# The first attention block in double steps, with each engine's order given by period

**Profile.** How to read it: one execution, slowest core, us unless ns; L and a number is a source line. 1 busy time by engine, 2 the same in 40 slices (tenths; PEclk the granted TensorE clock), 3 DMA queues, 4 the chain that set the end, 5 groups by cost and what they waited for, 6 DMA issues and landing times.

```text
span 628.9 us, 9110 instructions
## 1 busy us (share of the span) xinstructions
PE 610.3 (97%) x3048; PEld 488.3 (78%) x3048; DVE 424.7 (68%) x680; ACT 312.2 (50%) x668; POOL 289.0 (46%) x236
## 2 busy tenths in 40 slices
PE   4979999999999999999999999999999999999996
PEld 2557777777887777888888888888888888888884
DVE  5765556553565556455544489888869888599885
ACT  4663343342343433331111278766587677587662
POOL 4772557000000000003444488886758766487772
PEclk9999999999999999999999999999999999999998
DMA  6772152120011100021232310000010000100001
GB/s 211 224 265 72 66 188 102 41 80 18 6 58 45 52 17 20 14 68 67 94 95 87 95 34 0 1 2 0 1 67 0 0 0 0 67 1 1 1 1 70
DMA packets 24981, 35.06 MB, mean 56 GB/s; under 512 B 1904, under 2 KB 16496, under 8 KB 24944
## 3 DMA queue, kind: packets, MB, share of 16 engines
q1 hardware_dynamic: 24944, 34.61, 16.9%
HBM read 31.45 MB, written 3.15 MB: 55 GB/s over the span
## 4 chain that ended last, share of the span: by engine, by line
PE 91%; DVE 1%; POOL 1%; issue 0%; ACT 0%; POOLq 0%; DVEq 0%; ACTq 0%
PE ps_h L627 31%; PE ps_y L660 21%; PE ps_y L662 20%; PE ps_o L627 5%; PE ps_s L627 5%; PE ps_o L598 3%; PE ps_w L572 3%; PE ps_o L585 2%; PE ps_h L558 1%; PE ps_o L545 0%; POOL numer L1298 0%; POOL denom L1296 0%; POOL numer L1301 0%; ACT denom L822 0%; DVE g L1071 0%
## 5 line engine op out<-in xcount | busy, mean ns | idle before, releaser
L627 PE MATMUL ps_h<-xy_hi,win_hi 128*128 (+1 forms) x280 | 111.9, 400 | 0.0
L1289 POOL TENSOR_TENSOR win_lo<-stage,win_hi 128x1024 fp32r<-128x1024 f32 x8 | 19.2, 2406 | 198.9 <-DVE win_hi L1063 198.9
L627 PE MATMUL ps_h<-xy_lo,win_hi 128*128 (+1 forms) x280 | 109.3, 390 | 0.0
L627 PE MATMUL ps_h<-xy_hi,win_lo 128*128 (+1 forms) x280 | 109.1, 390 | 0.0
L1087 DVE RECIPROCAL ps_h<-denom 128x512 f32<-128x512 f32 x24 | 80.6, 3360 | 17.1 <-POOL denom L1296 16.6
L1296 POOL TENSOR_TENSOR denom<-denom,q_abs 128x512 f32<-128x512 f32 x48 | 62.6, 1304 | 62.5 <-ACT denom L822 62.5
L802 ACT ACTIVATE g_hi<-g 128x512 fp32r<-128x512 f32 x48 | 30.2, 629 | 98.8 <-PE ps_y L660 62.0
L660 PE MATMUL ps_y<-g_hi,wout_hi 128*128 128x512 f32 x192 | 77.6, 404 | 0.4 <-ACT g_hi L802 0.4
L660 PE MATMUL ps_y<-g_hi,wout_lo 128*128 128x512 f32 x192 | 75.1, 391 | 0.0
L1071 DVE TENSOR_SCALAR g<-ps_h,alpha_sb 128x512 f32<-128x512 f32 x48 | 36.0, 751 | 57.7 <-PE ps_h L627 55.9
L662 PE MATMUL ps_y<-wout_hi,g_hi 128*128 128x512 f32 x192 | 74.8, 390 | 0.0
(11 more groups left out here) (150 smaller groups left out, 1205.5 us busy)
## 6 DMA issues: line engine op xcount, KB each, us to landing
keys<-in_qk SPq DMA_DIRECT2D x22, 360.0 KB, 3.9
vv<-in_vt SPq DMA_DIRECT2D x22, 256.0 KB, 3.2
stage<-in_w_in SPq DMA_DIRECT2D x8, 512.0 KB, 3.5
stage<-in_w_out SPq DMA_DIRECT2D x8, 512.0 KB, 3.7
out<-xy_raw SPq DMA_DIRECT2D x12, 256.0 KB, 2.2
xy_raw<-in_w_in SPq DMA_DIRECT2D x4, 512.0 KB, 5.5
xy_raw<-in_w_out SPq DMA_DIRECT2D x4, 512.0 KB, 4.8
xy_raw_lo<-in_w_in SPq DMA_DIRECT2D x4, 512.0 KB, 5.2
```

The lines of the kernel that those rows point to most:

```text
L627: mm = pe.matmul(place, w[:, kc, cut], x[:, blk, kc, :], start=(kc == 0 and n == 0), stop=(kc == KC - 1 and n == 2))
L1289: pool.tensor_tensor(lo, raw, rounded, ALU.subtract).then_inc(w_ready, 1)
```

**Timings so far.**

| | us |
|---|---|
| median of 3 runs | 631.78 (629.47 to 632.15) |
| the profiled execution's own time | 630.58 |
| its span in the profile | 628.9 |
| busy: TensorE, VectorE, ScalarE, GpSimd | 610.3 (97%), 424.7, 312.2, 289.0 |
| TensorE in the chain that ended last | 91% of the span |

**Reference program.**

```python
scores = (1 / 8) * q @ k.T                       # 2 batches, 8 heads, 768 queries, 64 per head
keep = (pos_k < n_global) | ((rel >= 0) & (rel < n_local))     # n_global 8, n_local 96
dist = where(is_global & ~is_local, n_local, abs(rel))
scores = where(keep, scores - slope[head] * dist, -1e9)
a = exp(scores - max(scores)); a = a / (sum(a) + 1e-9)
x = (a @ v)                                      # 1536 tokens x 512
h = x @ w_in;  x = (max(h, 0) + alpha * min(h, 0)) @ w_out        # 512 -> 2048 -> 512
h = x @ w_in2; g = P(h) / (Q(h) + 1e-6); out = g @ w_out2         # P cubic, Q with |b0||h| + |b1|h*h
```

**Modification.** The first block's attention goes in eight double steps. Scores of a double lie in two of the four `ps_y` banks, exponentials are written to `prob` in SBUF instead of over the scores in PSUM and are normalised in place, and turned probabilities have two banks (`ps_h`) instead of one. The shared order is replaced by `in_turn`, by which each engine does, in period k, its own list of (task, k + offset). The fillers at the end are gone: the eight pieces of the first hidden product follow the last attend. ScalarE issues the load of the two limits and an early exponential (`table`) before it scales, the distances for later tiles are made before the first shift, GpSimd scales the second tile's queries without waiting for them and the third and fourth tile's after weight pieces 0 and 1 (before: 0 and 2), and the third of the last four stores is issued by ScalarE.

In the diff, runs of more than three removed lines and whole hunks of little weight are left out with "...".

```diff
         nn = sb("nn", [P, 2], F32)
         nn_bad = sb("nn_bad", [P, 5], F32)
-        negmax = sb("negmax", [P, 2, 2], F32)
-        rowsum = sb("rowsum", [P, 2, 2, 2], F32)
+        table = sb("table", [P, 1], F32)
+        negmax = sb("negmax", [P, 2, 2, 2], F32)
...
         ps_s = psum("ps_s", [P, 512])
         ps_y = psum("ps_y", [P, KC, TOK])
-        def first_s(i):
-            return (ps_y[:, 0:2], ps_y[:, 2:4], ps_w[:, :, :])[i % 3]
+        def first_s(d):
+            return ps_y[:, d % 2 * 2:d % 2 * 2 + 2]
         def first_t(i):
-            place = {STEPS - 2: ps_y[:, 2], STEPS - 1: ps_s[:, :]}.get(i, ps_h[:, 0])
+            return ps_h[:, i % 2].rearrange("p (h j t) -> p h j t", h=2, j=2)
+        def first_o(d):
+            return (ps_s if d % 2 else ps_o)[:, 0:2 * P].rearrange("p (a t) -> p a t", a=2)
+        def first_probT(i):
+            place = xy_raw[:, 1, i % 2] if i // 2 % 2 else probT[:, i % 2]
             return place.rearrange("p (h j t) -> p h j t", h=2, j=2)
...
+        def first_keys(d, at=0):
+            return slice(at + (OLD if d < 2 else 0), at + KEYS)
+        def sides(d):
+            return (1,) if d < 2 else (0, 1)
         side_rows = OLD, P
         side_cols = slice(0, OLD), slice(OLD, KEYS)
...
+        DOUBLES = STEPS // 2
+        def in_turn(order):
+            for k in range(-1, DOUBLES + 3):
+                for what, ahead in order:
+                    if 0 <= k + ahead < DOUBLES:
+                        yield what, k + ahead
...
                     src = w.rearrange("(m p) n -> p m n", p=P)[:, 2 * i:2 * i + 2, :]
                 sp.dma_start(staged(stage, n, kind), src).then_inc(w_in[layer][n % len(stage)], 16)
-            load_n(nn_i, n_in)
...
                     sp.wait_ge(y_read, (blk + BLOCKS + 1) * BT + (i + 1))
                     sp.dma_start(rows[:, blk, i, :], xy_raw[:, blk, i, :]).then_inc(out_done, 16)
             needed = load_outside(sp)
-            for i in range(BT):
+            for i in (0, 1, 3):
...
         @block.tensor
         def _(pe):
...
+            def first_score(d):
+                t, pair = d // 2, 2 * d % PAIRS
+                if d >= 2:
+                    pe.wait_ge(exped, 4 * d - 4)
+                    pe.wait_ge(early_q_scaled, d - 1)
+                for p in range(2):
+                    if d < 2:
+                        pe.wait_ge(q_scaled, 2 * d + p + 1)
+                    for h in range(2):
+                        part = slice(DH * h, DH * h + DH)
+                        mine = keys[part, t % 2, pair + p]
+                        mm = pe.matmul(first_s(d)[:, h, first_keys(d, KEYS * p)], mine[:, KEYS:QK], mine[:, first_keys(d)],
+                                       start=True, stop=True)
+                mm.then_inc(scored, 2)
+            def first_turn_prob(d):
+                if d == 0:
                     pe.wait_ge(zeroed, FILLS)
...
+                for p in range(2):
+                    i = 2 * d + p
+                    pe.wait_ge(prob_ready, 2 * i + 2)
+                    if d >= 1:
+                        pe.wait_ge(probT_ready, i - 1)
+                    for h in range(2):
+                        for j in sides(d):
+                            rows, cols = (P, slice(0, P)) if j == 0 and d == 2 else (side_rows[j], side_cols[j])
+                            mm = pe.transpose(first_t(i)[0:rows, h, j, :], prob[:, d % 2, p, h, cols], ident[:, :])
+                    mm.then_inc(prob_turned, 1)
+            def first_attend(d):
+                t, pair = d // 2, 2 * d % PAIRS
+                pe.wait_ge(probT_ready, 2 * d + 2)
+                pe.wait_ge(v_in[pair // 2], 16 * t + 16)
+                if d >= 2:
+                    pe.wait_ge(x_ready, 2 * d - 2)
+                for p in range(2):
+                    for h in range(2):
+                        for j in sides(d):
+                            cols = slice((2 * (pair + p) + h) * DH, (2 * (pair + p) + h + 1) * DH)
+                            rows = slice(0, side_rows[j])
+                            mm = pe.matmul(first_o(d)[DH * h:DH * h + DH, p, :], vv[rows, j, cols],
+                                           first_probT(2 * d + p)[rows, h, j, :], start=(j == sides(d)[0]), stop=(j == 1))
+                mm.then_inc(attended, 2)
             def first_hidden(m, kc):
-                pe.wait_ge(x_ready, STEPS - PAIRS + kc + 1)
+                pe.wait_ge(x_ready, STEPS - 2 + kc // 2 * 2)
                 if kc == 0:
                     pe.wait_ge(w_ready, hidden_piece(order1, m))
-                    pe.wait_ge(*((probT_ready, STEPS - 2) if m == 0 else (prob_ready, 2 * STEPS - 2)))
+                    pe.wait_ge(probT_ready, STEPS - 1 + m)
...
             steps = dict(score=score, turn_prob=turn_prob, attend=attend)
             first_steps = dict(score=first_score, turn_prob=first_turn_prob, attend=first_attend)
...
+            for what, d in in_turn((("score", 1), ("attend", -2), ("turn_prob", -1))):
+                if d < DOUBLES - 2 or what == "score":
+                    first_steps[what](d)
+            first_turn_prob(DOUBLES - 2)
+            first_turn_prob(DOUBLES - 1)
+            first_attend(DOUBLES - 2)
+            first_attend(DOUBLES - 1)
+            for m, kc in ((0, 0), (0, 1), (1, 0), (0, 2), (0, 3), (1, 1), (1, 2), (1, 3)):
                 first_hidden(m, kc)
             with pe.Fori(0, BLOCKS - 1) as blk:
...
                 act.activation(asked, asked, ACT.Copy, scale=qscale[:, pair:pair + 1]).then_inc(q_scaled, 1)
-            def first_exps(i):
-                cut = first_keys(i)
+            def first_exps(d):
+                if d >= 2:
+                    act.wait_ge(prob_turned, 2 * d - 2)
                 for h in range(2):
...
+                    act.wait_ge(biased, 4 * d + 2 * h + 2)
+                    for p in range(2):
+                        act.activation(prob[:, d % 2, p, h, first_keys(d)], first_s(d)[:, h, first_keys(d, KEYS * p)], ACT.Exp,
+                                       bias=negmax[:, d % 2, p, h:h + 1], scale=-1.0,
+                                       accum_out=rowsum[:, d % 2, p, h, 0:1]).then_inc(exped, 1)
+            def first_turn_prob(d):
+                if d >= 2:
+                    act.wait_ge(attended, 2 * d - 2)
+                cut = slice(sides(d)[0], 2)
+                for i in (2 * d, 2 * d + 1):
+                    act.wait_ge(prob_turned, i + 1)
+                    act.activation(first_probT(i)[:, :, cut, :], first_t(i)[:, :, cut, :], ACT.Copy).then_inc(probT_ready, 1)
+            def first_attend(d):
+                t, pair = d // 2, 2 * d % PAIRS
+                act.wait_ge(attended, 2 * d + 2)
+                act.activation(xy_hi[:, 0, pair:pair + 2, t * P:(t + 1) * P], first_o(d), ACT.Copy).then_inc(x_hi_ready, 2)
             def scaled(ab, d):
...
             steps = dict(scale=scaled, exp=exps, turn_prob=turn_prob, attend=attend)
             first_steps = dict(exp=first_exps, turn_prob=first_turn_prob, attend=first_attend)
+            act.dma_start(nn_i[:, :, :], both_n()).then_inc(n_in, 16)
+            act.wait_ge(scales_ready, 2)
+            act.activation(table[:, :], qscale[:, 0:1], ACT.Exp)
             act.wait_ge(scales_ready, HEADS)
             for g in range(PAIRS // 2):
                 act.wait_ge(qk_in[0][g], 16)
                 for pair in (2 * g, 2 * g + 1):
                     scale_q(0, pair)
-            for what, arg in prologue_events():
-                if what in first_steps:
-                    first_steps[what](arg)
+            for what, d in in_turn((("exp", 0), ("attend", -2), ("turn_prob", -1))):
+                if d < DOUBLES - 2 or what == "exp":
+                    first_steps[what](d)
+            first_turn_prob(DOUBLES - 2)
+            first_turn_prob(DOUBLES - 1)
+            first_attend(DOUBLES - 2)
+            first_attend(DOUBLES - 1)
             def before(blk, m):
...
             for j in range(0, KC, 2):
                 act.wait_ge(y_part_done, j + 1)
                 act.activation(xy_raw[:, BLOCKS - 1, j, :], ps_y[:, j, :], ACT.Copy).then_inc(last_by_act, 1)
+            act.wait_ge(last_by_act, 2)
+            tile_rows = out.rearrange("(b i p) n -> p b i n", p=P, i=BT)
+            act.dma_start(tile_rows[:, BLOCKS - 1, 2, :], xy_raw[:, BLOCKS - 1, 2, :]).then_inc(out_done, 16)
...
-                dve.memset(rowsum[:, :, :, 1], 1e-9)
+                for buf in range(2):
+                    dve.memset(rowsum[:, buf, :, :, 1], 1e-9)
                 dve.memset(den[:, 0, :], 1.0).then_inc(y_read, KC)
                 ng, nl = nn[:, 0:1], nn[:, 1:2]
-                own, mine = slice(NEAR, NEAR + P), dist[:, D_MID + OLD:D_MID + KEYS]
+                own, ours = slice(NEAR, NEAR + P), D_FIRST + OLD
                 dve.wait_ge(zeroed, 2)
                 chained(dve.tensor_scalar(ahead, rel, 0.0, FAR, ALU.is_lt, ALU.mult))
```

(101 more changed lines are left out.)

55 lines of the change are left out of this document (4 added, 51 removed).

**After the run.** Run time stayed within half a per cent, down by 0.35%.

The changed kernel takes 629.12 us (median of 20 runs, 626.88 to 631.80) against 631.53 us before (20 runs); the ratio is 0.9965, with a 95% interval of 0.9955 to 0.9975: 2.2 us faster by the ratio, 2.4 by the medians. The profiled execution has a span of 627.4 us (before: 628.9). The first output matmul of the first expert block starts at 51.23 us in place of 52.12.

A forecast was written before the change was run, and what follows sets the result against it. TensorE was taken to bound the kernel nearly everywhere except the first attention block, bound until about 44 us by a four-engine chain. 1 + 2.5 - 0.5 + 0.5, plus about 1 us for denser matmuls, gave 4.5 us: 627.3 us, range 623 to 631.

The forecast's parts named there:

- 1 + 1: First attention block: 1 us from the earlier table load, about 1 us if denser matmuls end the slow stretch sooner.
- VectorE's work per double step: Later stretch of the first attention block: period falls from 4.46 to 3.9 us, 2.5 us gained over four to five double steps.
- The start: Start of the first block: activation table loaded earlier, partly taken back by distances made before the first shift; 1 us gained.
- The slow stretch: 21.11 to 24.27 us, TensorE full: no gain but the head start, and about 1 us if denser matmuls end it sooner.
- The tail: After the last attend: five hidden calls, about 3.5 us, follow instead of six matmuls (1.69 us); 0.5 us lost.
- The last stores: Kernel end: SyncE issues four stores in 2.98 us; moving one to ScalarE gains about 0.5 us.
- The rival, lumped steps that make TensorE wait: Slow stretch lasts two double steps longer, 4 us lost, about 632 us; a slower kernel was given 0.07.

**Why the prediction was half right.**

The forecast was 627.3 us, 4.5 us of gain; measured are 629.12 us and 2.2 us (ratio 0.9965). The direction and the range of 623 to 631 us held, the size was twice too large: a gain of over 0.5% was held the likeliest (0.62), and 0.35% lies in the band that was given 0.31. The main cause: the change makes VectorE normalise a product of two operands in SBUF, `prob` and the inverses, and such a product waits while GpSimd reads SBUF for its weight splits. The 16 normalisings took 17.3 us in place of 9.4. With the inverses in PSUM, in the bank where the attend will land (VectorE then subtracts before it inverts), the kernel took 8.6 us for them and 622.2 us in all: the hold-ups cost the change 7 us, and the rest of it was worth 9. Two kernels that differ in nothing but the inverses' place, both with scores released late, took 638.7 and 630.1 us, which gives 8.7 us. No term of the sum had the hold-ups, and none had a gain of 9 us without them. That the range held is owed in part to these two errors having opposite signs, which is luck.

The Trainium skill says this on the page "SBUF — State Buffer", section "Who interferes with whom": a VectorE instruction with two SBUF inputs contends with a GpSimd instruction that reads SBUF, not with one that only writes; section "SBUF: two separate sides" adds that whoever starts first holds the shared ports for the whole instruction. The traces agree with that rule: a normalising issued at 17.22 us got its result out only after GpSimd's subtraction ended at 19.09 us, the stretches were gone with one operand in PSUM, and beside a GpSimd instruction that only writes a pair took its usual 1.18 us.

Where the gain came and went, read from one profiled execution of each kernel:

| up to | forecast: gained in this part, us | measured, us |
|---|---|---|
| end of the eighth normalising (26.14, changed 23.33) | 1 + 1 | 2.8 |
| end of the last normalising (43.75, changed 40.40) | 2.5 | 0.5 |
| first output matmul (52.12, changed 51.23) | -0.5 | -2.5 |

Point by point:

- **VectorE's work per double step, 3.9 us "with little idle".** This is the step that failed. It priced the normalising as in the kernel before, where one operand lay in PSUM (0.64 us); with both in SBUF it took 1.25 us on average and up to 2.37. The last four double steps took 4.3 us each, by the ends of the normalisings and by the starts of the scores alike, against 4.4 us for two steps before: 0.5 us gained in place of 2.5. Without the hold-ups the step was too cautious: with the inverses in PSUM and the keys loaded sooner a double step took 3.4 us.
- **The trap has two sides.** Exponentials in SBUF release the scores early. With them back in PSUM no normalising was stretched, but the scores waited for it, a double took 4.55 us, and the kernel took 629.9 us: the gain moved from one wait to another. The two prices roughly add up. Releasing the scores late cost 7.9 us where the inverses lay in PSUM (630.1 against 622.2) and 9.6 us where they did not (638.7 against 629.1).
- **What double steps kept.** The single-step kernel before with the exponentials in SBUF alone took 639.9 us, 8 us more than before, so double steps paid for a hold-up of that size. Whether they kept anything is not shown: the early table alone was worth 1.4 us and the third store on ScalarE alone 1.1 us by their ratios, together as much as the whole change.
- **The start, 1 us.** Right in kind: with that part alone the kernel was 1.4 us faster and the first output matmul started 1.9 us sooner, 1.15 us by the earlier first shift and the rest probably by TensorE coming to full speed sooner. In the changed kernel the distances that now stand ahead take some back, as forecast: its first shift starts at 6.71 us in place of 7.49.
- **The slow stretch.** Denser matmuls were given about 1 us. TensorE came to full speed some 10 us sooner (by 16.62 us eight matmuls of an attend took 0.66 us, in the kernel before only at 26.48), and up to the eighth normalising the gain was larger than forecast. But the hold-ups gave part of it back. After TensorE had waited 2.37 us at 17 to 19.6 us the granted clock fell, to 0.65 from 20 to 24 us; it fell again after further waits for normalised values from 30 us on, with 0.86 from 32 to 36 us and 0.50 from 36 to 44. At half speed 16 attend matmuls took 2.03 us in place of 1.15.
- **The tail, 0.5 us lost.** From the end of the last normalising to the first output matmul the kernel before took 8.4 us (43.75 to 52.12), the changed one 10.8 (40.40 to 51.23), with the granted clock at 0.50 from 40 to 44 us and 0.86 from 44 to 48: 2.5 us lost. In the six kernels of the study that went in double steps with a full clock there it took 8.9 to 9.8 us, 0.6 to 1.5 us lost. So the count of matmuls was about right (15 in 3.64 us), and the slow clock was not foreseen.
- **The last stores, 0.5 us.** Left open: that part alone made the kernel 1.1 us faster by its ratio (0.2 to 2.0), but the end of the profile is as long as before, 4.7 us from the last copy.
- **The rival, lumped steps that make TensorE wait.** It came true in part: TensorE waited 5.8 us for normalised values between 5 and 50 us, and the slow clock came back, as that sentence feared, though from a cause it did not name.

**What to carry to other kernels.**

Before an intermediate moves from PSUM to SBUF, count the SBUF operands of the VectorE instructions that will read it: with two, and GpSimd reading SBUF at the same time, price them at up to the length of the longest GpSimd instruction more (here 0.63 us became up to 2.37 beside subtractions of 2.35). Often the small operand can move instead, here four numbers per partition to a PSUM bank that is VectorE's own at that time (7 us). In a bank that the next scores need, the same move gained nothing, because the scores then waited. Where neither can move, shorter GpSimd instructions help (4.8 us here). A wait on a critical loop should be costed with its follow-up, a half-speed TensorE.

**What was not expected of the hardware.**

- Cutting GpSimd's subtractions to a quarter of their size cut the sum of the normalisings only from 17.3 to 12.9 us, but the time by 4.8 us. The longest still took 1.42 us, 0.8 us over its usual 0.63.
- The hold-up goes both ways: beside stretched normalisings GpSimd's casts took 1.45 us in place of 1.04.
- In the kernel before the granted clock stands at 1.00 in every window before 24 us, although an attend of eight matmuls takes 1.13 us there and 0.67 later. At the start of a trace the durations, not that column, tell TensorE's speed.
- An activation table loaded 3.5 us earlier (at 1.28 in place of 4.77 us) also moved the time at which TensorE's matmuls got fast, by about 3 to 4 us: the scores of a step (four matmuls) first took 0.66 us in place of 1.15 at 21.88 us, in the kernel before at 25.71.
